# Router logits from twelve bfloat16 matmuls a tile instead of four float32 ones

**Trace summary.** One profiled execution on the slowest core, in us unless ns is written; L12 is line 12 of the kernel. 1 busy time (PEld: TensorE's weight loads), 2 busy tenths in 40 slices (PEclk: granted clock), 3 DMA queues, 4 the chain that ended last, 5 costly groups with the idle time before them and its releaser, 6 DMA issues.

```text
span 912.5 us, 21552 instructions
## 1 busy us (share of the span) xinstructions
PE 883.0 (97%) x8176; PEld 795.6 (87%) x8177; DVE 371.7 (41%) x827; ACT 266.5 (29%) x488; POOL 163.8 (18%) x222
## 2 busy tenths in 40 slices
PE   8998999999999999999999999999979999999994
PEld 6897998989999898999989999898858888888883
DVE  5776885313223142232313223145754323624431
ACT  4564444222122121212221222125233122413311
POOL 5874302500000000000000000000123232423322
PEclk9999999999999999999999999999989999999997
DMA  9885733200000100001000010005061114215100
GB/s 265 243 228 162 237 112 119 86 24 24 13 34 0 45 1 11 34 0 46 0 18 28 9 37 0 23 1 203 29 220 49 44 46 159 105 39 212 43 33 18
DMA packets 52898, 68.50 MB, mean 75 GB/s; under 512 B 11886, under 2 KB 37614, under 8 KB 52848
## 3 DMA queue, kind: packets, MB, share of 16 engines
q1 hardware_dynamic: 46000, 45.20, 15.4%
q0 software_dynamic: 6560, 22.56, 7.9%
q10 hardware_dynamic: 288, 0.02, 0.0%
HBM read 54.11 MB, written 14.70 MB: 75 GB/s over the span
## 4 chain that ended last, share of the span: by engine, by line
PE 92%; DMA 3%; issue 2%; DVE 1%; SPq 1%; POOLq 0%; POOL 0%; ACT 0%; ACTq 0%; DVEq 0%
PE bank L1174 34%; PE bank L1195 15%; PE bank L1287 11%; PE bank L1315 11%; PE bank L1066 4%; PE bank L1143 4%; PE bank L1090 4%; PE bank L1302 2%; PE bank L1211 2%; PE bank L1126 1%; PE bank L1238 1%; PE bank L1204 1%; DMA e_w<-w 1%; DMA xg<-y_rows,early_rows 1%; PE bank L1164 1%
## 5 line engine op out<-in xcount | busy, mean ns | idle before, releaser
L849 DVE TENSOR_TENSOR prod<-silu,bank 128x256 f32<-128x256 f32 x108 | 45.5, 421 | 236.7 <-ACT silu L576 236.4
L1174 PE MATMUL bank<-x_hi,wg_hi 128*128 128x256 f32 x432 | 125.3, 290 | 0.0
L1174 PE MATMUL bank<-x_hi,wv_hi 128*128 128x256 f32 x432 | 122.3, 283 | 0.0
L1174 PE MATMUL bank<-x_lo,wv_hi 128*128 128x256 f32 x432 | 122.3, 283 | 0.0
L1174 PE MATMUL bank<-x_hi,wv_lo 128*128 128x256 f32 x432 | 122.2, 283 | 0.0
L1174 PE MATMUL bank<-x_hi,wg_lo 128*128 128x256 f32 x432 | 122.1, 283 | 0.0
L1174 PE MATMUL bank<-x_lo,wg_hi 128*128 128x256 f32 x432 | 122.1, 283 | 0.0
L576 ACT ACTIVATE silu<-bank 128x256 f32<-128x256 f32 x108 | 41.5, 384 | 253.0 <-PE bank L1174 253.0
L1195 PE MATMUL bank<-wo_hi,h_hi 128*128 128x512 f32 x216 | 86.7, 401 | 0.0
L1195 PE MATMUL bank<-wo_hi,h_lo 128*128 128x512 f32 x216 | 84.5, 391 | 0.0
L1195 PE MATMUL bank<-wo_lo,h_hi 128*128 128x512 f32 x216 | 84.3, 390 | 0.0
(11 more groups left out here) (199 smaller groups left out, 1608.0 us busy)
## 6 DMA issues: line engine op xcount, KB each, us to landing
e_w<-w SPq DMA_DIRECT2D x32, 512.0 KB, 5.8
stage<-w_out POOLq DMA_DIRECT2D x16, 384.0 KB, 4.0
x_in<-x_rows SPq DMA_DIRECT2D x9, 512.0 KB, 3.6
y_rows<-y_sb SPq DMA_DIRECT2D x18, 256.0 KB, 2.0
k_sb<-kT SPq DMA_DIRECT2D x16, 256.0 KB, 4.6
v_sb<-v SPq DMA_DIRECT2D x16, 256.0 KB, 4.7
q_sb<-qT SPq DMA_DIRECT2D x16, 256.0 KB, 3.8
x_rows<-x_sb SPq DMA_DIRECT2D x16, 256.0 KB, 3.7
```

What stands on the lines that cost most here:

```text
L849: dve.tensor_tensor(prod[:, c % 2, :], silu[:, c % 2, :], bank[2 + c % 2][:, 0:GT], ALU.mult).then_inc(prod_ready, 1)
L1174: mm = pe.matmul(acc[:, 0:GT], w[:, k, cols], x[:, k, :], start=(k == 0 and i == 0), stop=(k == KC - 1 and i == 2))
```

**Timings so far.**

| | before |
|---|---|
| median of 3 runs | 914.1 us (910.09 to 914.24) |
| profiled execution, its own time | 914.23 us |
| its span | 912.5 us |
| granted TensorE clock, mean | 0.991 |
| TensorE matmul (PE) busy | 883.0 us, 97% |
| weight load (PEld) busy | 795.6 us, 87% |
| VectorE (DVE) busy | 371.7 us, 41% |
| ScalarE (ACT) busy | 266.5 us, 29% |
| GpSimd (POOL) busy | 163.8 us, 18% |

**Reference program.**

```python
x = attention(q, k, v, w_phi)                    # 2304 x 512
y = (silu(x @ w_gate) * (x @ w_val)) @ w_out     # 512 -> 1536 -> 512
logits = y @ moe2_w_gate                         # 2304 x 8
e_idx = argmax(logits, axis=1)
gate_w = softmax(logits)[e_idx]
eom = sigmoid(y @ moe2_w_output_gate)            # 2304 x 8
for e in range(8):                               # 512 -> 1024 -> 512
    out[mask_e] = gate_w * eom[:, e] * (relu(y[mask_e] @ w1[e]) @ w2[e])
```

**Patch.** The router's weights and the output gate's (`w_lg`) are split once, by GpSimd, into three bfloat16 parts side by side, 48 columns a chunk. Each turned tile of y is split into three bfloat16 parts: ScalarE copies out the first, VectorE subtracts it (the remainder is written over the tile's own `y_sb`), copies the second and subtracts it to get the third. `gates` then runs, per chunk of 128 rows, three matmuls: the first part of y against 48 columns (all three parts of the weights), the second against 32, the third against 16; this is what the diff's `n` says, so six of the nine products are formed. `choose` first adds up each logit's three columns. The last tile's `gates`, `count_tokens` and `place` are put later in TensorE's order.

```diff
@@ pool
+                if n == n_gv:
+                    part = [w_parts[:, :, i * 2 * E:(i + 1) * 2 * E] for i in range(3)]
+                    pool.wait_ge(wlg_in, 32)
+                    pool.tensor_copy(part[0], w_lg[:]).then_inc(w_parted, 1)
...
+                    pool.tensor_tensor(part[2], w_rest[:], part[1], ALU.subtract).then_inc(w_parted, 1)
@@ act
+            def yt_high(g, i, t):
+                act.wait_ge(tr_done, i + 1)
+                act.wait_ge(lg_done, alone(act, g * TT + t + 1))
+                act.activation(y_parts[:, 0], bank[6 + t][:], ACT.Copy).then_inc(y_high, 1)
@@ act hidden
                     act.activation(silu[:, c % 2, :], bank[c % 2][:, 0:GT], ACT.Silu).then_inc(silu_done, 1)
+                    if c == 0 and not first:
+                        yt_high(g - 1, g * 6 + 3, 1)
@@ act, last group
+                if c == HALF + 1:
+                    yt_high(NG - 1, (NG - 1) * 6 + 4, 0)
             store_scales(scale_early, EARLY, 1)
             y_copy(NG - 1, 1)
+            yt_high(NG - 1, (NG - 1) * 6 + 5, 1)
@@ dve
             def y_turned(g, i, t):
-                dve.wait_ge(tr_done, i + 1)
-                dve.wait_ge(lg_done, alone(dve, g * TT + t + 1))
-                dve.tensor_copy(yT[:].rearrange("p c t -> p (c t)"), bank[6 + t][:]).then_inc(tr_free, 1)
+                dve.wait_ge(y_high, alone(dve, g * TT + t + 1))
+                dve.wait_ge(y_out[t], alone(dve, g * 16 + 32))
+                y_rest = y_sb[:, t, :]
+                dve.tensor_tensor(y_rest, bank[6 + t][:], y_parts[:, 0], ALU.subtract).then_inc(tr_free, 1)
+                dve.wait_ge(tr_free, alone(dve, i + 3))
+                dve.tensor_copy(y_parts[:, 1], y_rest).then_inc(y_parted, 1)
+                dve.wait_ge(y_parted, alone(dve, g * TT * 2 + (2 * t + 1)))
+                dve.tensor_tensor(y_parts[:, 2], y_rest, y_parts[:, 1], ALU.subtract).then_inc(y_parted, 1)
@@ dve choose
                 dve.wait_ge(lg_done, g * TT + (TT + 1))
+                then(dve.tensor_reduce(logits[:], bank[4][:, 0:TT * 6 * E].rearrange("p (t k e) -> p t e k", t=TT, k=3),
+                                       AX.X, ALU.add), base=base)
@@ pe
             def gates(g, i, t):
-                pe.wait_ge(tr_free, i + 3)
+                pe.wait_ge(y_parted, g * TT * 2 + (2 * t + 2))
                 for c in range(KC):
-                    mm = pe.matmul(bank[4][:, t * 2 * E:(t + 1) * 2 * E], yT[:, c, :], w_lg[:, c, :],
-                                   start=(c == 0), stop=(c == KC - 1))
+                    for part in range(3):
+                        n = (3 - part) * 2 * E
+                        mm = pe.matmul(bank[4][:, t * 6 * E:t * 6 * E + n], y_parts[:, part, c * P:(c + 1) * P], w_parts[:, c, 0:n],
+                                       start=(c == 0 and part == 0), stop=(c == KC - 1 and part == 2))
@@ pe, first expert tile
             turn_y(NG - 1, (NG - 1) * 6 + 5, 1)
             layer1(0, 0, 0, 2, KC)
+            layer1(0, 0, 1, 0, 2)
             gates(NG - 1, (NG - 1) * 6 + 5, 1)
-            layer1(0, 0, 1, 0, 2)
             turn_h(0, 0)
+            layer1(0, 0, 1, 2, KC)
             count_tokens(NG - 1)
-            layer1(0, 0, 1, 2, KC)
             turn_rows(1)
             layer2(0, 0, 0, 1)
             turn_h(0, 1)
-            layer2(0, 0, 1, 4)
+            layer2(0, 0, 1, 6)
             place(NG - 1)
-            layer2(0, 0, 4, EC)
+            layer2(0, 0, 6, EC)
```

More of the change, by code:

```diff
@@ L89, in build @@
         w_lg = sb("w_lg", [P, KC, 2 * E])
+        w_parts = sb("w_parts", [P, KC, 3 * 2 * E], BF16)
+        w_rest = sb("w_rest", [P, KC, 2 * E])
+        logits = sb("logits", [P, TT, 2 * E])
         r_d, r_e = (sb(f"r_{i}", [P, TILES, E]) for i in "de")
@@ L147, in build @@
         y_sb = sb("y_sb", [P, TT, DM], F32, m_ctx)
-        yT = sb("yT", [P, KC, P], F32, m_ctx)
+        y_parts = sb("y_parts", [P, 3, KC * P], BF16, m_ctx)
         wo_lo = sb("wo_lo", [P, FC, DM], F32R, m_ctx)
@@ L214, in build @@
         lg_done = sem("lg_done")
+        w_parted = sem("w_parted")
+        y_high = sem("y_high")
+        y_parted = sem("y_parted")
         small = sem("small")
@@ L450, in _ @@
                     load(n + 1)
+                if n == n_gv:
+                    part = [w_parts[:, :, i * 2 * E:(i + 1) * 2 * E] for i in range(3)]
+                    pool.wait_ge(wlg_in, 32)
+                    pool.tensor_copy(part[0], w_lg[:]).then_inc(w_parted, 1)
+                    pool.wait_ge(w_parted, 1)
+                    pool.tensor_tensor(w_rest[:], w_lg[:], part[0], ALU.subtract).then_inc(w_parted, 1)
+                    pool.wait_ge(w_parted, 2)
+                    pool.tensor_copy(part[1], w_rest[:]).then_inc(w_parted, 1)
+                    pool.wait_ge(w_parted, 3)
+                    pool.tensor_tensor(part[2], w_rest[:], part[1], ALU.subtract).then_inc(w_parted, 1)
                 if n == n_gv + n_o:
@@ L566, in x_high, with hidden @@
                 act.activation(x_hi[:, c, :], bank[at][:, 0:GT], ACT.Copy).then_inc(xhi_ready, 1)
-            def hidden(g):
+            def yt_high(g, i, t):
+                act.wait_ge(tr_done, i + 1)
+                act.wait_ge(lg_done, alone(act, g * TT + t + 1))
+                act.activation(y_parts[:, 0], bank[6 + t][:], ACT.Copy).then_inc(y_high, 1)
+            def hidden(g, first=False):
                 def high(c):
@@ L587, in _, with group @@
                 x_high(c + 1, c, 6 + c % 2)
-            with act.Fori(0, NG - 1) as g:
-                hidden(g)
+            def group(g, first):
+                hidden(g, first)
                 y_copy(g, 0)
                 for c in range(KC):
+                    if c == 2:
+                        yt_high(g, g * 6 + 6, 0)
                     x_high(g * 6 + (4 + c + 1 + c // 2), c, x_bank[c])
                 y_copy(g, 1)
+            group(0, True)
+            with act.Fori(1, NG - 1) as g:
+                group(g, False)
             def e_high(half, at, i):
@@ L741, in y_turned @@
             def y_turned(g, i, t):
-                dve.wait_ge(tr_done, i + 1)
-                dve.wait_ge(lg_done, alone(dve, g * TT + t + 1))
-                dve.tensor_copy(yT[:].rearrange("p c t -> p (c t)"), bank[6 + t][:]).then_inc(tr_free, 1)
-            STEPS_R = 14
+                dve.wait_ge(y_high, alone(dve, g * TT + t + 1))
[6 more added lines that the diff above has]
+                dve.tensor_tensor(y_parts[:, 2], y_rest, y_parts[:, 1], ALU.subtract).then_inc(y_parted, 1)
+            STEPS_R = 15
             STEPS_0 = 5
@@ L752, in choose @@
                 chained[0] = 0
-                lg = bank[4][:, 0:TT * 2 * E].rearrange("p (t e) -> p t e", t=TT)
+                lg = logits
                 dve.wait_ge(lg_done, g * TT + (TT + 1))
+                then(dve.tensor_reduce(logits[:], bank[4][:, 0:TT * 6 * E].rearrange("p (t k e) -> p t e k", t=TT, k=3),
+                                       AX.X, ALU.add), base=base)
                 then(dve.tensor_reduce(g_top[:], lg[:, :, 0:E], AX.X, ALU.max), base=base)
@@ L766, in place_tokens @@
                 dve.wait_ge(g_hot_ready, alone(dve, g + 1))
-                before_g = bank[4][:, 64:64 + TT * E].rearrange("p (t e) -> p t e", t=TT)
+                before_g = bank[4][:, 128:128 + TT * E].rearrange("p (t e) -> p t e", t=TT)
                 then(dve.tensor_tensor(g_rank[:], before_g, over_tiles(count[:], TT), ALU.add),
                      dve.tensor_scalar(g_col[:, 0], g_best[:], -float(TILES), float(E * TILES), ALU.mult, ALU.add),
-                     dve.tensor_tensor(g_z[:], bank[4][:, 0:TT * 2 * E].rearrange("p (t e) -> p t e", t=TT)[:, :, E:2 * E],
+                     dve.tensor_tensor(g_z[:], logits[:, :, E:2 * E],
                                        g_hot[:], ALU.mult), base=base)
                 then(dve.tensor_tensor(g_rank[:], g_rank[:], g_hot[:], ALU.mult),
-                     dve.tensor_tensor(count[:], count[:], bank[4][:, 96:96 + E], ALU.add),
+                     dve.tensor_tensor(count[:], count[:], bank[4][:, 160:160 + E], ALU.add),
                      dve.tensor_reduce(r_z[:, bass.ds(g * TT, TT)], g_z[:], AX.X, ALU.add), base=base)
@@ L855, in hidden @@
                         base = (g - 1) * STEPS_R + STEPS_0
-                        if c == 1:
+                        if c == 0:
                             y_turned(g - 1, g * 6 + 3, 1)
@@ L1218, in count_tokens @@
                 for t in range(TT):
-                    at = bank[4][:, 64 + t * E:64 + (t + 1) * E]
+                    at = bank[4][:, 128 + t * E:128 + (t + 1) * E]
                     pe.matmul(at, before[:], g_hot[:, t], start=True, stop=(t == 0))
@@ L1223, in count_tokens @@
                 for t in range(TT):
-                    mm = pe.matmul(bank[4][:, 96:96 + E], ones[:], g_hot[:, t], start=(t == 0), stop=(t == TT - 1))
```

(3 more changed lines are left out.)

**After the run.** Faster: a run takes 0.71% less time than it did.

The kernel after took 907.39 us (median of 9 runs, 903.79 to 908.37), the kernel before in the same comparison 913.27 us (median of 9, 910.09 to 914.24): ratio 0.9929, 95% interval 0.9915 to 0.9943, so faster by 0.6 to 0.9%. The profiled execution took 907.39 us, with a span of 905.5 us.

What follows compares the result with a forecast made beforehand. TensorE's matmul chain was taken to set the time in the feed-forward groups, and the list of places behind the last. The terms gave 914.1 - 7.9 + 1.4 + 0.3 = 907.9 us; predicted were 907.6 us, range 904.5 to 912.

Steps and rivals of the forecast that it cites:

- first term: In the feed-forward groups' TensorE chain, a tile's logits take 0.44 us less, 7.9 us over 18 tiles.
- The added margin for up to 48 columns: In `gates`, 0.03 us for each new bfloat16 matmul, against about 0.025 us for `count_tokens`' small ones with 8 columns.
- The splitting inside the groups costs nothing: Between `turn_y` and `gates`, some 2.5 us of splitting fits a gap of 2.76 + 0.44 + 2.75 us; TensorE shouldn't wait.
- The last tile's splitting costs 0.3 us: Before the last tile's `gates` there is no such gap, which may cost 0.3 us.
- strongest way to come out slower: Last group: splitting, queued behind y's store, holds `gates` and places; at 0.06 us a matmul no saving remains: 915.5 us.
- The new order of the last tile gives 1.4 us back: Behind the last group, `place` comes six matmuls later at 0.23 us each, giving back 1.4 us as more TensorE idling.
- The sum: Whole kernel: 914.1 - 7.9 + 1.4 + 0.3 = 907.9 us, while the stated prediction was 907.6 us.
- the end hangs on the list of places: Behind the last group, the chain runs from `place` over VectorE and two transfers to the experts' weights; TensorE idles 6.0 us.

**Why the prediction was right.**

Forecast were 907.6 us, in a range from 904.5 to 912; measured were 907.39 us, against 913.27 us before. The main cause of the gain: a tile's logits, which stand in TensorE's unbroken sequence 18 times, went from 0.80 us to 0.30 us. With the float32 matmuls put back and everything else of the change kept, the kernel took 915.32 us, no faster than before (ratio 1.001, 0.9992 to 1.0028); with the twelve matmuls run twice, 914.33 us.

- **The matmuls.** The forecast's first term was 0.44 us less a tile, 7.9 us in all, from an estimate of 0.03 us a matmul, 0.005 us above the 0.025 us of the small matmuls with 8 columns in the same trace. They took 0.025 us, so it was 0.50 us a tile and 9.0 us in all. The added margin for up to 48 columns was not needed: with 48 columns in all twelve the piece grew from 0.30 to 0.32 us only.
- **The splitting inside the groups costs nothing,** since the gap between a tile's transposes and its logits, some 6 us, is longer than the splitting, put at 2.5 us. Right: TensorE waited for it nowhere before the last group, though VectorE's busy time rose by 24 us, and nowhere for GpSimd's splitting of the weights. In a row the splitting takes 3.0 us rather than 2.5, from the end of the transposes to the third part (ScalarE 0.60, VectorE 0.69, 0.43 and 0.69 us, and the handing over between them).
- **The last tile's splitting costs 0.3 us,** since its gap is short. Right: TensorE waited 0.34 us for it. This profile has another 0.28 us for tile 0 of the last group, whose splitting on VectorE waited 1.0 us for the store of y. In five of six other profiles with this splitting and the last tile's `gates` in their new place, a second one of this very kernel among them, the wait for tile 0 is missing and only 0.32 to 0.35 us for tile 1 is there. The forecast's strongest way to come out slower was that the splitting, late behind that store, holds up the logits and the list of places; the mechanism is there, its size is 0.3 us at most.
- **The new order of the last tile gives 1.4 us back,** since `place` comes six matmuls later. Half right. In the kernel before, the new order alone puts the list of places 1.3 us later after the first group's start, though the times (914.49 against 914.51 us) do not resolve it. With the splitting there, the old order is no cheaper. In its profile TensorE idles 1.70 us for the splitting, and the clock then falls to 0.50 for 3.4 us; `place` comes 9.0 us behind `gates` instead of 7.6. With seven unused matmuls put into the idle stretch the clock stayed at 1.00 and `place` came 7.5 us behind `gates`. The times resolve neither (908.88 and 908.52 us, both with the ratio 0.993 to before, as the kernel after). The order belongs to the splitting, and the forecast priced it alone.
- **The sum.** The profiles differ by 7.0 us in span, and by 7.6 us from the first group's start (which came 0.6 us later): 9.0 from the matmuls, less 1.4 for the order and 0.6 for waits, and 0.7 us between `place` and the arrival of the experts' weights, which vary as much from profile to profile. The forecast sum was 7.9 - 1.4 - 0.3 = 6.2 us, with the matmuls' term 1.1 us too small.
- **How near the number came is in part luck.** The sum gives 907.9 us and the forecast says 907.6, without a reason. It starts from 914.1 us, the median of three runs, where nine runs of the kernel before gave 913.27. The medians differ by 5.9 us and their interval stands for 5.2 to 7.8 us, so they can't tell the forecast's 6.2 us from the 6.9 us that the profile shows gained by the start of `place`.

The forecast also said that the end hangs on the list of places. In twelve profiles TensorE's long wait for the weights ended 25.9 to 27.7 us behind the start of `place`, wherever `place` lay. The clearest pair: with the long wait filled by unused matmuls in both kernels, and `place` six matmuls earlier in one (the remainder of y in its own buffer as well), the wait ended 1.6 us sooner, counted from the first group; that kernel took 904.26 us, 3.3 us less than the kernel after on the same chip. Most of this gain, 2.8 of the 3.8 us between the two profiles, is the clock that stayed at 1.00 behind the wait. With the experts' weights fetched without waiting for the gather of rows, in place of the filling, it took 902.38 us. With `place` earlier and nothing else changed the kernel took 906.36 us, which does not resolve the effect.

**What to carry to other kernels.**

A small matmul in a saturated TensorE sequence is priced by its number of instructions and their pitch in the chain (0.100 us for each half of a float32 one, 0.025 us for a bfloat16 one), not by its mean length of 169 to 252 ns nor, up to the 48 tried here, by its columns: three times as many bfloat16 matmuls cost less than half. What the splitting adds on other engines is free only where the gap before its use is longer than its chain of some 3 us; where the gap is shorter, move other matmuls into it, since an idle stretch of 1.7 us was paid a second time in the clock. And where the end hangs on a chain outside TensorE, look for what it needs least: here a fetch of weights waited for a gather that it did not depend on, and starting it earlier, with the list of places 1.5 us sooner and the remainder of y in its own buffer, gave 5.2 us together.

**What the runs showed of the hardware.**

- An idle stretch of 1.70 us, in a sequence otherwise full, was followed by a granted clock of 0.50 (1.2 instead of 2.4 GHz) that began 1.4 us after the work had resumed and lasted 3.4 us, at a cost of 1.5 us. Seven matmuls put into the stretch kept it at 1.00. After a wait of 2.2 us for gathered rows, in the version that fetches the weights without waiting, the clock fell 0.9 us after the work had resumed, for 3.4 us; waits of 2.1 and 2.3 us right behind 22 unused matmuls left it alone, and so did waits of 0.3 us. These are one traced execution each.
- Behind the long wait of 5.0 to 6.8 us the clock was 0.50 for 3.4 to 6.0 us of the resumed work in ten profiles, and about half of that was lost: the rest of the kernel took 231.4 to 232.8 us, against 230.0 us in the two profiles in which the clock stayed at 1.00. Two profiles of the same kernel had 3.4 and 5.9 us of it, and so differ by 1.1 us behind the wait.
- Loading 128x128 weights took 96 ns in bfloat16 and 192 ns in float32, and the starts were 25 and 100 ns apart. The Trainium skill's page "TensorE: Matmul & The Clock Gate", section "Weight-path perf modes — Fast Weight Load (FWL) and DoubleRow", says that a faster weight load is in force for 128 weights of a type other than FP32; the ratio of 2 in these rows is in line with its figure of about 2, but no run here shows that the type alone, or this faster load, makes it.
- One 512 KB piece of a fetch of 4 MB, the one that the chain waits for (the third or the fourth of eight), took between 6.7 and 8.3 us from issue to landing in twelve profiles of nearly the same program. A gather of 128 rows that took 3.3 to 3.5 us alone took 5.69 us beside such a fetch. Effects of 1 us in the stretch behind the fetch could be read from points of the trace, and not from medians of 5 to 10 runs.
